# Another order for the mixing steps of a recurrent layer with a channel network

### What is the reference?

```python
# per token t (all heads): m, C, n are the running state
m_new = np.maximum(f_gate + m, i_gate)
f_stab, i_stab = np.exp(f_gate + m - m_new), np.exp(i_gate - m_new)
C = f_stab * C + i_stab * einsum('bhd,bhe->bhde', v, k)
n = f_stab * n + i_stab * k
y = sigmoid(o_gate) * (C @ q) / max(|n . q|, 1)

# x: y as (batch, 768, 320)
h = x.transpose(0, 2, 1) @ U @ V          # U 768x32, V 32x768
u = x + h.transpose(0, 2, 1)
out = u + np.maximum(u @ w_ch1, 0) @ w_ch2  # 320 -> 1280 -> 320
```

### Which lines change?

Only the order of steps changes, and one bank. In batches two to four z is done in three parts (two chunks, three chunks behind the transposes, the last one). The second held-back down comes as a whole behind the three turns; in the last batch its first half stands before them, and it goes to the recurrence's free bank `ps_update`. In all batches the mixing of the second half moves from before the ups to between ups of the first block (after the second, third and fourth up).

```diff
@@ dense_units
         units += [(("up", b, blk, m), 8 * BT) for m in range(NM)]
+        if blk == 0:
+            for c in range(TB, NC):
+                units.insert(2 * c - TB - 1, (("mix", b, c), DM))
@@ first_mixing
-    steps += [("mix", 0, i) for i in range(TB, NC)]
@@ mixing
-    held = [step for t in HELD for step, _ in downs(b - 1, NBLK - 1, t)]
+    first, second = [[step for step, _ in downs(b - 1, NBLK - 1, t)] for t in HELD]
     nxt = b + 1 < B
-    steps = [("z", b, 0, NC - 1)]
-    if nxt:
-        steps += [("scores", b + 1, 0)]
-    steps += [("unturn", b, NC - 1), ("combine", b, NC - 1)]
-    steps += held[0:1]
+    steps = [("z", b, 0, 2)]
+    steps += [("scores", b + 1, 0)] if nxt else []
+    steps += [("unturn", b, NC - 1), ("combine", b, NC - 1), ("z", b, 2, NC - 1), first[0]]
+    steps += [("weigh", b + 1, 0, 0)] if nxt else []
     steps += [("finish", b, NC - 1)]
-    if nxt:
-        steps += [("weigh", b + 1, 0, 0), ("weigh", b + 1, 0, 1), ("wv", b + 1, 0), ("fade", b + 1, 1)]
-    steps += [("z", b, NC - 1, NC)]
-    steps += held[1:2]
+    steps += [("weigh", b + 1, 0, 1), ("wv", b + 1, 0), ("fade", b + 1, 1)] if nxt else []
+    steps += [("z", b, NC - 1, NC), first[1]]
     steps += [("mix", b, c) for c in range(TB)]
     if nxt:
-        steps += [("scores", b + 1, 1)]
-    steps += held[2:3]
-    steps += [("turn", b, 0, 0), ("turn", b, 0, 1)]
-    steps += held[3:4] + [("turn", b, 0, 2)]
+        steps += [("scores", b + 1, 1), ("values", b + 1, 0), ("lift", b + 1, 0)]
+    else:
+        steps += second[0:1]
+    steps += [("turn", b, 0, k) for k in range(KD)]
     if nxt:
-        steps += [("values", b + 1, 0), ("update", b + 1, 0), ("lift", b + 1, 0)]
-    steps += [("mix", b, c) for c in range(TB, NC)]
-    if nxt:
-        steps += [("grow", b + 1, 0), ("keep", b + 1, 1), ("wv", b + 1, 1)]
-    return steps
+        return steps + [("update", b + 1, 0), *second, ("grow", b + 1, 0), ("keep", b + 1, 1), ("wv", b + 1, 1)]
+    return steps + second[1:2]
@@ bank, bank_free
+LAST_HELD = ("down", B - 2, NBLK - 1, TB - 1)
+            if use == LAST_HELD:
+                return ps_update[:, 0:n]
+                if use == LAST_HELD:
+                    pe.wait_ge(state_made, B * (NC - 1))
+                    return
```

More of the change, by code:

```diff
@@ L225, in uses @@
             key = (kind, *at[:{"z": 1, "down": 3}.get(kind, len(at))])
-            if not (kind == "z" and at[1] > 0 or kind == "down" and at[3] > 0):
+            if not (kind == "z" and at[1] > 0 or kind == "down" and at[3] > 0 or key == LAST_HELD):
                 begun[key] = len(begun)
```

### What did one profiled run look like?

One profiled execution on the slowest core, in us unless ns is written; L12 is line 12 of the kernel. 1 busy time (PEld: TensorE's weight loads), 2 busy tenths in 40 slices (PEclk: granted clock), 3 DMA queues, 4 the chain that ended last, 5 costly groups with the idle time before them and its releaser, 6 DMA issues.

```text
span 386.0 us, 7611 instructions
## 1 busy us (share of the span) xinstructions
PE 359.8 (93%) x3093; PEld 326.8 (85%) x3093; DVE 185.3 (48%) x382; ACT 139.1 (36%) x353; POOL 94.6 (25%) x117
## 2 busy tenths in 40 slices
PE   7798757999999989999999989999999998999997
PEld 5677545899999968999999978999999877999996
DVE  6569965655525433635434443735443433331321
ACT  4548431844433430534343521544242101320310
POOL 4258634323413130414322140414330000000000
PEclk9859889999999999999999999999999998999999
DMA  6999995452464161443454261432110000000000
GB/s 188 263 304 309 304 231 157 137 156 82 135 197 152 64 176 58 135 121 99 140 174 153 83 186 43 137 103 77 58 37 2 17 19 17 0 19 17 19 17 34
DMA packets 23641, 44.58 MB, mean 115 GB/s; under 512 B 3048, under 2 KB 12888, under 8 KB 23608
## 3 DMA queue, kind: packets, MB, share of 16 engines
q1 hardware_dynamic: 23608, 44.11, 38.1%
HBM read 40.01 MB, written 4.09 MB: 114 GB/s over the span
## 4 chain that ended last, share of the span: by engine, by line
issue 40%; PE 38%; POOL 15%; DVE 2%; ACT 1%; DMA 1%; SPq 0%; POOLq 0%; DVEq 0%
PE ps_mlp L924 5%; PE ps_mlp L926 5%; PE ps_mlp L925 5%; PE ps_mlp L905 4%; POOL g_max L580 4%; PE ps_mlp L906 4%; PE ps_mlp L907 4%; POOL faded L613 3%; POOL kept_sb L603 3%; PE ps_scores L790 3%; POOL wv L598 2%; POOL y_sb L619 2%; PE ps_mlp L911 2%; PE ps_mlp L910 2%; PE ps_y L802 1%
## 5 line engine op out<-in xcount | busy, mean ns | idle before, releaser
L1125 DVE SCALAR_TENSOR_TENSOR h_lo<-ps_mlp,h_hi 128x384 fp32r<-128x384 f32 x80 | 44.4, 556 | 68.7 <-ACT h_hi L689 68.7
L924 PE MATMUL ps_mlp<-w_down_hi,h_hi 128*128 128x320 f32 x240 | 76.2, 317 | 0.4 <-DVE ut_lo L1120 0.4
L925 PE MATMUL ps_mlp<-w_down_lo,h_hi 128*128 128x320 f32 x240 | 73.9, 308 | 0.0
L926 PE MATMUL ps_mlp<-w_down_hi,h_lo 128*128 128x320 f32 x240 | 73.8, 308 | 0.0
L689 ACT ACTIVATE h_hi<-ps_mlp 128x384 fp32r<-128x384 f32 x80 | 39.1, 489 | 85.0 <-PE ps_mlp L911 85.0
L905 PE MATMUL ps_mlp<-ut_hi,w_up_hi 128*128 128x384 f32 x160 | 57.7, 361 | 0.8 <-DVE u_rows L1114 0.6
L907 PE MATMUL ps_mlp<-ut_hi,w_up_lo 128*128 128x384 f32 x160 | 54.4, 340 | 0.0
L906 PE MATMUL ps_mlp<-ut_lo,w_up_hi 128*128 128x384 f32 x160 | 54.4, 340 | 0.0
L619 POOL TENSOR_TENSOR y_sb<-y_sb,den 128x320 f32<-128x320 f32 x24 | 17.3, 722 | 120.7 <-DVE den L1092 120.7
L924 PEld LDWEIGHTS ps_mlp<-w_down_hi,h_hi 128*128 128x128 f32 x240 | 45.0, 188 | 1.7 <-DVE ut_lo L1120 0.6
L683 ACT ACTIVATE probs<-g_max,gate_cols 128x128 f32<-128x128 f32 x144 | 45.3, 391 | 0.1
(11 more groups left out here) (90 smaller groups left out, 509.0 us busy)
## 6 DMA issues: line engine op xcount, KB each, us to landing
qk<-qk_heads SPq DMA_DIRECT2D x24, 448.0 KB, 4.3
g_max<-gate_rows SPq DMA_DIRECT2D x18, 512.0 KB, 3.9
kv<-kv_rows SPq DMA_DIRECT2D x24, 324.0 KB, 4.7
o_sb<-o_rows SPq DMA_DIRECT2D x8, 480.0 KB, 4.3
out<-out_sb SPq DMA_DIRECT2D x24, 160.0 KB, 1.8
faded<-state_decays SPq DMA_DIRECT2D x40, 80.0 KB
scratch<-w_down SPq DMA_DIRECT2D x5, 320.0 KB, 7.9
g_max<-w_up SPq DMA_DIRECT2D x4, 320.0 KB, 6.7
```

Source lines behind the costliest of these rows:

```text
L924: pe.matmul(o, h_hi[:, m, ts], w_down_hi[:, m], start=(m == 0), stop=False)
L925: pe.matmul(o, h_hi[:, m, ts], w_down_lo[:, m], start=False, stop=False)
L926: last = pe.matmul(o, h_lo[:, m, ts], w_down_hi[:, m], start=False, stop=(m == NM - 1))
L1125: dve.scalar_tensor_tensor(out=h_lo[:, m], in0=bank(use, BT), scalar=0.0, in1=h_hi[:, m].bitcast(F32), op0=ALU.max, op1=ALU.subtract).then ...
```

### What were the times without the change?

| what | value |
|---|---|
| median of 3 runs | 386.88 us (386.49 to 387.7) |
| profiled execution: time, span | 387.7 us, 386.0 us |
| TensorE matmuls busy | 359.8 us (93%) |
| VectorE, ScalarE, GpSimd busy | 185.3, 139.1, 94.6 us |
| mean granted TensorE clock | 0.969 |
| last unturn ends to x_sb ready, last batch | 310.1 to 312.8 us |
| starts of following up matmuls, last batch | 0.32 us apart from 325.9 to 328.8 us, 0.18 us later |

### What was predicted before the run?

The prediction took TensorE, busy 93% of the span, to set the end. From 386.9 us it took 6.4 us of waits and 0.9 us of clock, added 1.7 us of costs, and got 381.3 us, range 379.3 to 384.0.

### Did it help?

The kernel now needs 1.0% less time.

The kernel with the change takes 385.15 us (median of 11 runs, 380.95 to 386.4); the kernel before, run beside it, 387.88 us (11 runs, 386.49 to 392.16). The ratio is 0.9899, 95% interval 0.9858 to 0.9941: faster by 1.0%, about 3.9 us (the difference of the means; the medians differ by 2.7 us), where 5.6 us had been forecast. The 385.15 us themselves lie above the forecast's range of 379.3 to 384.0 us; that range was counted from a before of 386.9 us, and 0.9899 of this is 383.0 us, inside it.

The account below looks back on a forecast made before the run.

Parts of the forecast that it names:

- 6.4 us of waits: TensorE's waits in the mixings of batches two to four: 3.1 + 1.8 + 0.9 + 0.6 us would go.
- 0.9 us before the third mix: In the mixings of batches two to four, the third mix still waits for the down before it; 0.9 us stays.
- Three chunks of z behind the transposes: While x_sb is made: about 1.8 us of added work as cover; the longest such wait is 1.3 us.
- The clock at the end: Behind the last mixing, slow ups cost 1.5 us; if the gaps go, the clock may hold, counted as 0.9 us saved.
- Switches and mixes between ups: Twelve single mixes breaking the stream of ups, and one more switch for z: about 1 us lost.
- new bank waits: Mixes take turns in the three banks with ups: new short waits, about 0.7 us lost.
- the way to a slower kernel: Ups wait behind VectorE's longer queue, half a microsecond at 12 to 15 places, clock drops: about 388.5 us; chance of slower 0.03.

### Why the gain was real and smaller than forecast

**Main cause.** The new order in batches two to four saves about 9 us, 8 of them by the order of z, turns and held-back down alone, and batch one gives about 4 us back, because two weight splits (VectorE's part in preparing `w_down`) came to stand before a mix on VectorE, so that an up waited 1.98 us for its PSUM bank. What is left, 5.0 us from the first mix to the last matmul, lies near the 5.6 us of the forecast by luck: two misses of 3.5 and 4.1 us go opposite ways. With batch one put back to the old order the kernel took 381.4 us (0.983 of before), with the whole change 385.15 us (0.990), and with batch one alone changed 392.9 us (1.0145). Between the first mixes of batches one and two the traces show the loss twice as the same 4.13 us: 82.91 against 78.78 us with the rest of the change, 84.49 against 80.36 us without it. With the splits moved behind the three mixes 3.43 us of it were gone.

**The terms of the sum that held.** The forecast took 6.4 us of waits in the last three mixings as removable and let 0.9 us before the third mix stay. TensorE's waits from 100 us on fell from 7.7 to 1.3 us (both with 0.4 us before a down that the forecast did not count), the difference is 6.4 us, and the 0.9 us before the third mix are still there. Three chunks of z behind the transposes and the held-back down did cover the time until x_sb, in all three batches: no wait for x_sb is left there.

**The clock at the end: sized too low.** The forecast counted 0.9 of the 1.5 us that the slow ups of the last mixing cost. All of it came back: the granted clock from 320 to 330 us went from 0.83 to 1.00. With the old last mixing it fell in both kernels traced, with the new order in none of four.

**Switches and mixes between ups: priced too high.** One us had been set against the gain for twelve single mixes between ups and one more switch of z. With batch one as before and the second half's mixing put back in front of the ups in batches two to four too, these batches took 0.92 us more by the stages of the traces, so there the mixes between ups were no loss but a small gain. The whole times do not show it: 380.3 us with these mixes in front, 381.4 us with them between the ups. From the first mix of batch two on, the whole change saves 7.5 us (229.39 against 236.91 us), and 1.6 us more come from the stage before it once batch one is put back (78.78 against 80.36 us): 9.1 us, where 5.6 had been forecast. About 1.2 us of it lies in the last batch, which is 4.19 us shorter behind its first mix, and is neither the two waits that stood there (1.46 us) nor the clock (1.5 us); the runs do not split it further.

**The step that failed.** The term for new bank waits, 0.7 us over all batches, was sized too low, for batch one. The forecast counted batch one's three mixes among its twelve, but looked at no wait of that batch. There a single bank wait was 1.98 us, and the clock fell behind it: the ups started 0.32 instead of 0.18 us apart, and the recurrence's matmuls behind them were slow too, which cost about 1.5 us against the same steps of the kernel before (an estimate from the two timelines). Together that is about the 3.43 us that moving the splits gave back. The mechanism had been named, as the way to a slower kernel: mixes between ups behind VectorE's longer queue, and a clock that drops. It had been expected at a dozen to fifteen places, half a microsecond each. It happened at one place, where VectorE has 2 us of other work in the list. The kernel's list of units (`dense_units`) shows that place: the positions at which the splits are put in are counted in the list that the mixes have just made longer.

**Why one pair of profiles says 1.9 us.** The spans were 386.0 and 384.1 us. From the first mix to the last matmul the difference is 4.97 us; before the first mix the run after was 3.08 us longer, in steps whose order is the same. Six traces of kernels equal up to there put the first mix at 65.5 to 68.7 us. The difference over all runs, 3.9 us, lies between. Whether the start differs by chance or with the program is open. Against the kernel before, the four kernels with mixes between ups, in any batch, came out 1 to 3 us worse over all their runs than from the first mix on, and the one with all mixes in front came out the same (8.2 and 8.05 us shorter); the intervals of the ratios are too wide to tell.

### What carries over to other kernels?

When a step is moved in a list that several engines walk in order, read what stands around its new place on the engine that frees its buffer, in each batch apart: a batch with its own extra work needs its own place. A position counted in a list moves when something is put in ahead of it. Compare runs by stages between steps that both kernels have; a difference of 3 us before the first such step hid more than half of the gain in one pair of spans.

### What did the runs show of the hardware?

The granted clock fell soon behind some short pauses of TensorE. After 1.98 us of idleness among ups (two kernels) the mean clock of the ten microseconds was 0.83; after pauses of 0.58 and 0.88 us within the old last mixing (two kernels) it was 0.83 too. Where those pauses were taken away it was 1.00. A pause of this length does not always bring it down: behind this one of the kernel before (in brackets the idle time) the clock was 1.00 up to 80 us, and behind its pauses of 1.30 us in the mixings of batches two and three it was 1.00 too.

```profile
63.75 0.81 PE L870 MATMUL ps_mlp<-x_sb,u_sb 128*128 128x320 f32 x2 [1.88 <-DVE x_sb L1101]
```

The Trainium skill (TensorE: Matmul & The Clock Gate, "What's actually happening") gives the clock gate two states, 1.2 and 2.4 GHz. The trace agrees: the ups start 0.32 us apart in the slow stretches and 0.18 us elsewhere, and a mean of 0.83 is a mixture: in the kernel after the clock was 0.50 from 84 to 86 us and 1.00 from 87 to 90 us.

The two splits took 2.07 us where GpSimd's product of faded and q still ran when they began, and 1.54 us where it had ended. Of the five single instructions of the kernel after (min, median, max in ns) one was long, while the kernel before had none above 821 ns:

```profile
L1144 DVE TENSOR_TENSOR w_down_lo<-scratch,w_down_hi x5: 812/818/1336, 48.6 to 81.6; 128x640 fp32r<-128x640 f32 x5
```

GpSimd's instruction ran from 79.68 to 80.98 us, the splits began at 80.32 us. The Trainium skill (VectorE: DVE Perf Modes, "Two Vector instructions with no wait between them") says that VectorE's second read interface to SBUF is shared with GpSimd. The row fits that, with 0.5 us; no run here tried it by itself. It can also go the other way: in the kernel before GpSimd's product for kept_sb began at 29.21 us, shortly before two splits of `w_up`, and took 2.31 us instead of its usual 0.47, while the splits kept their 1.55 us.
